# A recurrent cell, attention with experts and a token and channel mixer in one launch: another order and another distribution of work in the first stage

**Profile.** One profiled execution on the slowest core, in us unless ns is written; L12 is line 12 of the kernel. 1 busy time (PEld: TensorE's weight loads), 2 busy tenths in 40 slices (PEclk: granted clock), 3 DMA queues, 4 the chain that ended last, 5 costly groups with the idle time before them and its releaser, 6 DMA issues. The chain is left out here.

```text
span 385.3 us, 7526 instructions
## 1 busy us (share of the span) xinstructions
PE 355.7 (92%) x2920; PEld 308.3 (80%) x2920; DVE 207.4 (54%) x439; ACT 168.4 (44%) x377; POOL 68.1 (18%) x79
## 2 busy tenths in 40 slices
PE   8979699998788999999977988999999999999996
PEld 3668577787676988988855878979899899899896
DVE  4976968765479778687887543641121321132122
ACT  7377364544467677476666433431111111111110
POOL 4353545430001111000543340000000000000000
PEclk9998799999999999999998999999999999999999
DMA  7962335300604133030342110000000100010001
GB/s 220 269 203 70 110 111 141 106 2 1 165 0 125 43 75 91 2 74 10 84 111 73 43 62 0 2 1 3 0 2 0 68 2 0 2 68 2 0 0 70
DMA packets 12067, 23.19 MB, mean 60 GB/s; under 512 B 1504, under 2 KB 8416, under 8 KB 12032
## 3 DMA queue, kind: packets, MB, share of 16 engines
q1 hardware_dynamic: 10832, 19.22, 17.7%
q10 hardware_dynamic: 864, 1.97, 1.7%
q0 software_dynamic: 336, 1.51, 1.4%
HBM read 17.59 MB, written 1.97 MB: 51 GB/s over the span
## 5 line engine op out<-in xcount | busy, mean ns | idle before, releaser
L1572 PE MATMUL psS<-w_ch_hi,rT_lo 128*128 128x320 f32 x144 | 44.5, 309 | 0.0
L1572 PE MATMUL psS<-w_ch_lo,rT_hi 128*128 128x320 f32 x144 | 44.4, 309 | 0.0
L1572 PE MATMUL psS<-w_ch_hi,rT_hi 128*128 128x320 f32 x144 | 44.3, 308 | 0.0
L1271 DVE SCALAR_TENSOR_TENSOR rT_lo<-psB,rT_hi 128x512 fp32r<-128x512 f32 x18 | 12.5, 692 | 49.1 <-ACT rT_hi L908 49.1
L1271 DVE SCALAR_TENSOR_TENSOR rT_lo<-psBcell,rT_hi 128x512 fp32r<-128x512 f32 x18 | 12.5, 692 | 47.3 <-ACT rT_hi L908 47.3
L822 ACT ACTIVATE pr<-psS,negmax 128x768 f32<-128x768 f32 (+5 forms) x48 | 30.1, 638 | 12.7 <-issue 8.7
L908 ACT ACTIVATE rT_hi<-psBcell 128x512 fp32r<-128x512 f32 x18 | 10.8, 599 | 52.1 <-PE psBcell L1282 52.1
L908 ACT ACTIVATE rT_hi<-psB 128x512 fp32r<-128x512 f32 x18 | 10.8, 599 | 50.6 <-PE psB L1282 50.6
L1282 PE MATMUL psS<-ks,qs 128*128 128x512 f32 (+3 forms) x128 | 30.1, 361 | 0.0
L1141 DVE TENSOR_REDUCE negmax<-psS 128x1 f32<-128x768 f32 (+5 forms) x48 | 27.5, 616 | 4.2 <-PE psS L1467 4.2
L1572 PEld LDWEIGHTS psS<-w_ch_hi,rT_hi 128*128 128x128 f32 x144 | 27.0, 188 | 1.3
(11 more groups left out here) (305 smaller groups left out, 910.9 us busy)
## 6 DMA issues: line engine op xcount, KB each, us to landing
kq<-in_k_q SPq DMA_DIRECT2D x24, 160.0 KB
ks<-ks SPq DMA_DIRECT2D x8, 384.0 KB, 4.3
vone<-in_v SPq DMA_DIRECT2D x12, 164.0 KB
sig<-in_og ACTq DMA_DIRECT2D x6, 320.0 KB, 7.4
knat<-in_kn SPq DMA_DIRECT2D x12, 160.0 KB
raw<-in_w_ch SPq DMA_DIRECT2D x6, 320.0 KB, 2.9
out_x<-fin SPq DMA_DIRECT2D x12, 160.0 KB, 1.9
raw<-in_w_tok SPq DMA_DIRECT2D x4, 384.0 KB, 4.1
```

The source lines that it names most:

```text
L1271: nc.vector.scalar_tensor_tensor(rT[t % RR][1][:, :], ps[:, :], 0.0, as_f32(rT[t % RR][0][:, :]), ALU.max, ALU.subtract).then_inc(free(key ...
L1572: last = nc.tensor.matmul(ps[:, 512 * (a % 2):512 * (a % 2) + D], lw, rw, start=(m == 0 and j == 0), stop=(m == CM - 1 and j == 2))
```

**Old kernel.**

| what | value |
|---|---|
| time, median of three runs | 386.95 us (386.19 to 388.68) |
| profiled execution: own time, span | 387.18 us, 385.3 us |
| busy over the span: TensorE, VectorE, ScalarE, GpSimd | 92%, 54%, 44%, 18% |
| TensorE busy in 20 to 30, 30 to 40, 40 to 50, 50 to 60 us | 7.89, 10.00, 6.64, 9.84 us |
| TensorE busy in 80 to 90, 90 to 100, 100 to 110, 110 to 120 us | 10.00, 7.10, 6.95, 8.69 us |
| VectorE busy in 10 to 20, 40 to 50, 50 to 60, 60 to 70 us | 9.01, 7.60, 8.01, 7.67 us |
| granted TensorE clock in 30 to 40, 40 to 50, 50 to 60 us | 0.86, 0.66, 1.00 |

**Task.**

```python
def _attn_ref(q, k, v, i_gate, f_gate, o_gate):    # 2 batches, 8 heads, 768 steps, 40 channels
    for t in range(S):
        m_new = np.maximum(f_gate[:, :, t] + m, i_gate[:, :, t])
        f_stab = np.exp(f_gate[:, :, t] + m - m_new)
        i_stab = np.exp(i_gate[:, :, t] - m_new)
        m = m_new
        C = f_stab * C + i_stab * np.einsum('bhd,bhe->bhde', vt, kt)
        n = f_stab * n + i_stab * kt
        h_tilde = np.einsum('bhde,bhe->bhd', C, qt)
        denom = np.maximum(np.abs((n * qt).sum(-1)), 1.0)
        o = 1.0 / (1.0 + np.exp(-o_gate[:, :, t]))
        y[:, :, t] = o * h_tilde / denom

def _moe_ref(x, w_gate, wq, wk, wv, wo):           # x [2, 768, 320], 4 experts of width 64
    # for each expert: causal attention softmax(q k^T / 8) v @ wo, weighted by the top two gates

def _moe2_ref(x, w_tok1, w_tok2, w_ch1, w_ch2):    # mixes tokens (256 wide), then channels (1536 wide)
    h = np.maximum(x.transpose(0, 2, 1) @ w_tok1, 0.0) @ w_tok2
    u = x + h.transpose(0, 2, 1)
    return u + np.maximum(u @ w_ch1, 0.0) @ w_ch2
```

**Patch.** In the first stage: the gates come in one request (forget and input gates stacked, broadcast to three copies) instead of six; the chain runs in six parts of one chunk; parts 2 to 5 take two turns of the loop each, and their cuts are made on ScalarE and GpSimd in the turn behind; `sigmoid(x)` is computed as `(1 + tanh(x/2)) / 2`, the half folded into the denominator, in six pieces spread over the turns; the output gates' requests move to the synchronous engine's queue; the product of values and decay moves from VectorE to GpSimd; the order of the steps on TensorE, ScalarE and VectorE changes; the projections of the next layer are distributed differently over the last turns, and one of them moves behind the first two attention steps; warm-up products go from 30 to 24 and from 3 twice to 2 once.

```diff
-WARM_UP = 30
-KEEP_UP = 3
+WARM_UP = 24
+KEEP_UP = 2
...
-        tail = {NT - 1: v0[0:1], NT: v0[1:3] + [k0], NT + 1: [v0[3], k1, q0], NT + 2: [q1] + v0[4:]}
+        tail = {NT - 1: v0[0:2], NT: [v0[2], k0], NT + 1: [v0[3], q0, k1], NT + 2: [q1, v0[4]]}
+        late_v = v0[5:]
...
         for t in range(NT + 3):            # TensorE
             if t < NT:
                 order.append(("scores", t))
-            if B < t + 1 < NT:
+            if 2 <= t <= NT + 1:
+                order.append(("back", t - 2))
+            if t >= 3:
+                order.append(("xT", t - 3))
+            if t + 1 < NT:
+                order.append(("expo", t + 1))
+            if B <= t + 1 < NT:
                 order.append(("egrow", t + 1))
             if 1 <= t <= NT:
                 order.append(("cell", t - 1))
                 if t - 1 < NS:
                     order.append(("state", t - 1))
-            if t + 1 < NT:
-                order.append(("expo", t + 1))
-            if t + 1 == B:
-                order.append(("egrow", t + 1))
-            if 2 <= t <= NT + 1:
-                order.append(("back", t - 2))
-            if t >= 3:
-                order.append(("xT", t - 3))
             order += tail.get(t, [])
...
-        order += [("att", 0), ("att", 1)]
+        order += [("att", 0), ("att", 1)] + late_v
...
+        TANH_AT = {0: 0, 1: 1, 3: 2, 5: 3, 7: 4, 9: 5}
+        OG_LOAD_AT = {1: (0, 1), 3: (2, 3), 6: (4, 5)}
...
-        SIG_AT = 2
-        GATE_PARTS = [(0, P), (P, 2 * P), (2 * P, 4 * P), (4 * P, S)]
-        CHAIN_A = {0: 2, 3: 3}
-        CHAIN_B = {1: 2, 4: 3}
-        FIRST_CUT = {1: 2, 4: 3}
-        SECOND_CUT = {2: 2, 5: 3}
-        first_at = {3 + 2 * j: j for j in range(N_FIRST)}
+        CHAIN_A = {2 * c - 4: c for c in range(2, CHUNKS)}
+        CHAIN_B = {2 * c - 3: c for c in range(2, CHUNKS)}
+        CUT_AT = {2 * c - 2: c for c in range(2, CHUNKS)}
+        first_at = {7: 0, 9: 1, 10: 2, 11: 3}
...
-            for k_ in range(3):
-                sp.dma_start(fgs[BH * k_:BH * (k_ + 1), :], fg).then_inc(gates_in, 16)
-                sp.dma_start(brel[BH * k_:BH * (k_ + 1), :], ig).then_inc(gates_in, 16)
+            sp.dma_start(gates[:, :, :], fig.unsqueeze(0).to_broadcast([3, BH, 2, S])).then_inc(gates_in, 16)
...
             for t in range(NT):
                 load_qk(t)
                 load_kv(t)
+                for j in OG_LOAD_AT.get(t, ()):
+                    part = slice(OG_ORDER[j] * NT // OP, (OG_ORDER[j] + 1) * NT // OP)
+                    sp.dma_start(sig[:, part, :], og[:, part, :]).then_inc(og_in[j], 16)
...
+            def weigh_values(t):           # GpSimd; taken out of VectorE's stream
+
+                pool.wait_ge(tile_in[t % RA], 16 * DMAS_TILE * (t // RA + 1))
+                after_read(pool, ("expo", t))
+                if t >= 2:
+                    after_pe(pool, ("state", t - 2))
+                nc.gpsimd.tensor_tensor(vw[t % 2][:, :, :], vone[t % RA][:, 0:H * HD1].rearrange("p (h c) -> p h c", h=H),
+                                        dec[t % 2][:, :, P - 1:P].to_broadcast([P, H, HD1]), ALU.mult)\
+                    .then_inc(vw_ok, 1)
...
             for t in range(NT):            # GpSimd
+                if t - 1 in CUT_AT:
+                    gate_left(CUT_AT[t - 1])
+                    gate_parts(CUT_AT[t - 1])
+                if t < NS:
+                    weigh_values(t)
                 if t >= B:
...
-                nc.scalar.activation(sig[:, part, :], sig[:, part, :], ACT.Sigmoid).then_inc(sig_ok, 1)
+                nc.scalar.activation(sig[:, part, :], sig[:, part, :], ACT.Tanh, scale=0.5).then_inc(sig_ok, 1)
...
             for t in range(NT + 3):        # ScalarE
-                if B < t + 1 < NT:
+                if t in CUT_AT:
+                    cut(CUT_AT[t], False)
+                if t in first_at:
+                    piece_hi(first_at[t])
+                if t >= 3:
+                    xT_hi(t - 3)
+                if t in CUT_AT:
+                    cut(CUT_AT[t], True)
+                if t + 1 < NT:
+                    decay(t + 1)
+                if 2 <= t <= NT + 1:
+                    x_twice(t - 2)
+                if B <= t + 1 < NT:
                     query_decay(t + 1)
-                if t >= 3:
-                    x_twice(t - 3)
                 if 1 <= t <= NT:
                     y_evac(t - 1)
-                if t + 1 < NT:
-                    decay(t + 1)
-                if t + 1 == B:
-                    query_decay(t + 1)
-                if t == 0:
-                    cut(1, True)
-                if t in SECOND_CUT:
-                    cut(SECOND_CUT[t], True)
-                if t in FIRST_CUT:
-                    cut(FIRST_CUT[t], False)
-                if t == SIG_AT:
-                    sigmoids(OG_ORDER[OG_EARLY:])
-                if t >= 3:
-                    xT_hi(t - 3)
-                if t in first_at:
-                    piece_hi(first_at[t])
+                if t in TANH_AT:
+                    gate_tanh(TANH_AT[t])
                 for key in tail.get(t, []):
                     (qk_hi if key[0] == "qkproj" else v_evac)(key)
...
             for t in range(NT + 3):        # VectorE
-                if t < NT:
+                if t < 2:
                     numerators(t)
-                    if t < NS:
-                        weigh_values(t)
-                if 1 <= t <= NS:
-                    state_step(t - 1)
+                if 2 <= t <= NS + 1:
+                    state_step(t - 2)
                 if t in CHAIN_A:
                     gate_chain_a(CHAIN_A[t])
                 if t in CHAIN_B:
                     gate_chain_b(CHAIN_B[t])
-                if t > NT:
-                    xT_lo(t - 3)
                 if 2 <= t <= NT + 1:
                     normalise(t - 2)
-                if 3 <= t <= NT:
+                if t >= 3:
                     xT_lo(t - 3)
+                if 2 <= t < NT:
+                    numerators(t)
```

More of the change, by code:

```diff
@@ L34, with mlstm_moe_mixer @@
 BLK = HALF + HD
-WARM_UP = 30
-KEEP_UP = 3
+WARM_UP = 24
+KEEP_UP = 2
 NEG = -1.0e30
 AFLOOR = -104.0
-def mlstm_moe_mixer(nc, k_q, kn, v1, og, ig, fg, w_in, w_out, w_tok1, w_tok2, w_ch1, w_ch2, out):
+def mlstm_moe_mixer(nc, k_q, kn, v1, og, fig, w_in, w_out, w_tok1, w_tok2, w_ch1, w_ch2, out):
     NT = k_q.shape[0]
-    BH, S = ig.shape
+    BH, _, S = fig.shape
     CHUNKS = S // P
@@ L159, in mlstm_moe_mixer @@
         xn = [main(f"xn{r}", [P, KC * P]) for r in range(2)]
-        prep = [x_reg(nm, [GR, S]) for nm in ("fgs", "brel", "m_run", "alog", "keep_flat")]
-        fgs, brel, m_run, alog, keep_flat = prep
+        gates = x_reg("gates", [GR, 2, S])
+        fgs, brel = gates[:, 0, :], gates[:, 1, :]
+        m_run, alog, keep_flat = [x_reg(nm, [GR, S]) for nm in ("m_run", "alog", "keep_flat")]
         keep = keep_flat[:, :].rearrange("p (c t) -> p c t", c=CHUNKS)
@@ L378, in mlstm_moe_mixer @@
                 take(key, ("B4",))
+            elif kind == "back":
+                take(key, ("B6",))
             elif kind == "state":
                 take(key, ("B7",))
-            elif kind == "back":
-                take(key, ("B6",))
             elif kind == "xT":
@@ L425, in mlstm_moe_mixer @@
         OG_ORDER = [0, 3, 1, 4, 2, 5]
-        OG_EARLY = 2
+        TANH_AT = {0: 0, 1: 1, 3: 2, 5: 3, 7: 4, 9: 5}
+        OG_LOAD_AT = {1: (0, 1), 3: (2, 3), 6: (4, 5)}
         og_in = [sem(f"og_in{r}") for r in range(OP)]
@@ L498, in mlstm_moe_mixer, with chunk @@
         sp_pieces.append(list(range(N_FIRST + 3 * RW, NPIECE)))
-        def part_of(c):
-            return next(k_ for k_, (lo, hi) in enumerate(GATE_PARTS) if hi > c * P)
+        def chunk(c):
+            return slice(c * P, (c + 1) * P)
         def as_f32(ap):
@@ L631, in gate_left @@
             def gate_left(part):
-                cols = slice(*GATE_PARTS[part])
+                cols = chunk(part)
                 pool.wait_ge(cut_ok, 2 * part - 1)
@@ L640, in gate_parts @@
                     .then_inc(parts_ok, 1)
+            def weigh_values(t):
[6 more added lines that the diff above has]
+                    .then_inc(vw_ok, 1)
             pool.wait_ge(parts_ok, 1)
-            for r in range(2, RA):
-                nc.gpsimd.memset(kq[r][:, :, :, :], 0.0).then_inc(kq_zero[r], 1)
+            nc.gpsimd.memset(kq[3][:, :, :, :], 0.0).then_inc(kq_zero[3], 1)
             gate_left(1)
@@ L653, in _ @@
                     nc.gpsimd.tensor_tensor(qg[t % 2][:, :, :], kq[t % RA][:, 1, :, :], eg[t % 2][:, :, :], ALU.mult).then_inc(qg_ok, 1)
-                if t in SECOND_CUT:
-                    gate_left(SECOND_CUT[t])
                 if B <= t < NS:
@@ L662, in _ @@
                         .then_inc(decayed, 1)
-                if t in SECOND_CUT:
-                    gate_parts(SECOND_CUT[t])
                 if t in first_at:
-                    pool.wait_ge(decayed, t - B + 1)
```

(69 more changed lines are left out.)

**Outcome.** New time over old: 1.026, so slower.

The changed kernel takes 397.72 us (median of 4 runs, 395.36 to 397.85) against 386.71 us before (4 runs). The ratio is 1.026, with a 95% interval of 1.021 to 1.031: slower by about 11 us, where 10 us faster had been forecast.

A forecast was written before the change was run, and what follows sets the result against it. TensorE was taken to set the first stage's pace, 5.85 us a tile, whenever nothing stalls it. Recovering 6 us of stalls, 2 at the start and 2 before the attention makes 10: 386.95 - 10 = 377 us, range 370 to 385.

The forecast's parts named there:

- One request, issued 2.3 us sooner but larger, should give 2 us.: At the start, VectorE waits 3.46 us for the last of six gate requests; one request recovers 2 us, all on the path.
- The projections in a new order should fill 2 us.: Between tile 11 and the attention, TensorE idles about 6 of 20 us; reordered projections fill 2 of them.
- Of these 8.6 us I count 6 as recovered.: Tiles 3 to 6, stalled by gate chain and sigmoids, take 26.1 us instead of 17.5; the change recovers 6 us.
- My rival: Tiles: GpSimd and VectorE slow each other, VectorE 1 us longer in twelve, near 391 us; 0.07 for slower by over 1%.
- The tanh needs no table of its own beside the exponential's: On ScalarE in the first stage, tanh replacing the sigmoid was expected to need no table beside the exponential's; no separate size given.
- everything behind the ranking only shifted: Everything behind the first-stage changes, up to the kernel's end, should only shift in time; no size of its own.

**Why the prediction was wrong.**

**The main cause.** Two small pieces of the change cost the time, and neither does arithmetic: the single gate request with its broadcast of three, and the order of the last turns. The request alone, read from 48 rows instead, gives 5.8 us back (397.7 to 391.9). Putting the projections of the last turns where they were gives 2.3 us more, and VectorE's old order in the last two turns another 2.2 us: together 10.2 us, and the kernel stands at 387.5 us, level with the kernel before (ratio 1.001, 0.998 to 1.004). By the ratios to the kernel before on each chip the three are 5.1, 3.0 and 1.8 us; the last two are near the spread of the runs, and rest on the traces as well. The other way round, the kernel before with only the broadcast request and VectorE's new order in the last turns takes 396.65 us (ratio 1.026), the whole loss.

**"One request, issued 2.3 us sooner but larger, should give 2 us."** This step failed. It costed the gates' one request, which was to replace six, by when it is issued and how large it is, but not by its shape. With the broadcast the gates are ready 10.15 us after the issue, and the scores of tile 0 come 5.4 us later than before; TensorE idles for 6.51 us ahead of the first exponents, and the scores then take 1.79 instead of 1.16 us. The term itself was of the right size for a request without the broadcast: with 48 rows the scores of tile 0 start at 10.11 us, 2.1 us before the 12.19 of the kernel before.

**"The projections in a new order should fill 2 us."** This step failed too: the turns from the last tile to the ranking of the expert gates, which lies behind the first two attention steps, lost 6.5 us. I had looked at TensorE's idle time (6 of 20 us) and not at what it waited for. The kernel before had an exception in VectorE's order: in the last turns it made the low part of a transposed tile ahead of the next normalisation, as the keys' projection behind it needs that part. The change drops the exception. Then either the keys wait for it (3.2 us, with the queries put behind them) or, as the change has it, the queries go ahead, and the keys' copy is issued 7.4 us later than before, 4.0 of them from the tiles ahead; the attention waits 4.65 us for it, and the granted clock falls to 0.66 of full speed from 110 to 120 us. Putting the keys back in front of the queries alone changed nothing (397.57 us): the wait for the copy shrank to 3.2 us, and one of 3.2 us for the late operand came up instead. With request, projections and VectorE's order put back, the last tile to the attention still takes 25.8 us against 23.8 before; where these 2 us go stays open.

**"Of these 8.6 us I count 6 as recovered."** The 8.6 us were the excess of tiles 3 to 6 over the pace of the later tiles. Those three tiles did give 6.1 us (26.1 to 20.1 us), but the loop gave only 1.1 us from tile 2 to tile 11 (60.4 to 59.3 us): the other six tiles became 5.0 us slower, a term that I had put at nothing. Tile 6 to tile 11 had set the pace at 5.85 us a tile, with TensorE as the engine that sets it; now it is 6.58 us, and in 25 to 85 us TensorE waits six times, 7.3 us in all, for the normalisation on VectorE (3.4 us, once, before, in 25 to 81 us). My rival had named the reason: GpSimd and VectorE slow each other. In the loop of the changed kernel the chain's operations of 128 columns take 0.48 to 1.07 us on average where they take 0.22 to 0.47 us beside an idle GpSimd, 12.5 us in all (mean less the time beside an idle GpSimd, four of each of seven), those that are stretched ending just behind an operation of GpSimd, and VectorE is busy above 9 of 10 us from 20 to 60 us. In the kernel with the request and the projections put right, cutting the weighting on GpSimd to one column of 41 (so that the state of the values is left out) and nothing else took the time from 389.7 to 386.7 us, a tile from 6.66 to 6.27 us, and TensorE's wait for the normalisation from 8.3 to 5.4 us. So moving 0.81 us of a tile to GpSimd did not free 0.81 us of VectorE. What the rival had wrong was its role: this ate the gain, it did not make the kernel slower. Its 391 us does not follow from its own terms either: 12 us on top of 377 are 389.

**What held.** The tanh needs no table of its own beside the exponential's: ScalarE loads one table in the changed kernel and four, of 1.28 us each, before, two of them around the block of sigmoids. The Trainium skill, "ScalarE: Activation LUTs", section "Table sets: the hidden batching unit", lists the two functions in one set; the trace agrees, with its single load. What the tanh was worth by itself was not tried. And everything behind the ranking only shifted, by 10.5 us at the ranking and at the end.

**What to carry to other kernels.**

A request's price depends on its shape: a broadcast put in front as the slowest dimension made 288 KB take 10.15 us to be usable where the same bytes from 48 rows took 3.9. Before an order is changed, ask of every exception in it what it was for: an operand that is made two operations later in a stream can cost a wait at a place where nothing else is ready, and the clock on top. And work moved from a full engine to an idle one is only moved if the two do not slow each other: look for the same operation at different durations in one trace, and at when the neighbour's operation ended.

**What the runs showed of the hardware.**

- VectorE beside GpSimd: an operation of one input in SBUF (the clamp, 48 by 128) takes 0.22 us alone and up to 1.18 us beside GpSimd's product of 512 columns, one of two inputs in SBUF 0.28 and up to 1.19 us beside the same product, 1.78 us beside one of 772 columns that takes 1.82 us. In the changed kernel, from 25 us on, the clamp ends 0.08 us behind the GpSimd operation that it ran beside, the chain's two-input operations without a scan 0.13 to 0.15 us, its scans 0.27 or 0.28 us, so what is added depends on how much of GpSimd's operation was left. Operations with one input in PSUM do not change: the weighted scores take 1.21 to 1.23 us and the low part of a tile 0.54 to 0.56 us throughout. The Trainium skill, "GPSIMD Engine Reference", section "Key points", says that the engines share their SBUF interfaces and names just these cases, two inputs in SBUF or a mode with two ports; the trace agrees: the two-input operation above goes from 0.28 to 1.19 us. Under which of the two the clamp falls, no run shows.
- TensorE's clock: while it idled for 6.51 us at the start it was granted 0.54 in 12 to 14 us, and after 3.21 us in the last turns 0.50 (the lower of its two levels, 1.2 GHz), from 94 to 100 us; after 1.64 us at the same place it stayed at 1.00. A product of 384 columns took 0.52 us at the lower level and 0.34 us at the higher.
